# Token groups of 5, 7, 5, 7 in the routing, and a first room of 320 rows for expert 0 and 448 for expert 1

**Profile.** One profiled execution on the slowest core, in us unless ns is written; L12 is line 12 of the kernel. 1 busy time (PEld: TensorE's weight loads), 2 busy tenths in 40 slices (PEclk: granted clock), 3 DMA queues, 4 the chain that ended last, 5 costly groups with the idle time before them and its releaser, 6 DMA issues.

```text
span 1024.6 us, 15223 instructions
## 1 busy us (share of the span) xinstructions
PE 995.9 (97%) x6386; PEld 887.0 (87%) x6386; DVE 437.9 (43%) x854; ACT 339.6 (33%) x618; POOL 258.6 (25%) x158
## 2 busy tenths in 40 slices
PE   4999979999999999999999999999999999999998
PEld 3887869989999999999999998888888888888887
DVE  6889977222222322222222336534434344343332
ACT  6666633221121222222221225333333333333322
POOL 1003674203560706134160722201102011010000
PEclk9999989999999999999999999999999999999999
DMA  8998545421341323315041242101101011010000
GB/s 334 402 418 337 184 157 216 170 109 55 138 159 51 120 105 112 112 51 173 14 161 51 96 135 71 55 1 62 31 32 49 12 58 36 12 50 1 31 1 31
DMA packets 33484, 112.53 MB, mean 110 GB/s; under 512 B 4353, under 2 KB 17793, under 8 KB 28673
## 3 DMA queue, kind: packets, MB, share of 16 engines
q0 software_dynamic: 10032, 60.56, 16.5%
q1 hardware_dynamic: 23376, 50.91, 13.9%
HBM read 76.86 MB, written 34.60 MB: 109 GB/s over the span
## 4 chain that ended last, share of the span: by engine, by line
PE 89%; DVE 6%; issue 1%; POOL 1%; DMA 1%; ACT 1%; SPq 0%; DVEq 0%; ACTq 0%
PE bank L1099 22%; PE bank L1124 19%; PE bank L1149 19%; PE bank L1161 19%; PE bank L1081 2%; DVE ft L1306 1%; POOL expert_rows L540 1%; DVE am L1350 1%; PE bank L1120 1%; PE bank L1119 1%; PE bank L986 1%; PE bank L1037 1%; PE bank L1136 1%; PE bank L995 1%; DVE qk L1318 1%
## 5 line engine op out<-in xcount | busy, mean ns | idle before, releaser
L1099 PE MATMUL bank<-dxs,slots 128*128 128x448 f32 (+1 forms) x1152 | 245.2, 357 | 3.5 <-DVE dxs L1569 2.5
L1099 PEld LDWEIGHTS bank<-dxs,slots 128*128 128x128 f32 x1152 | 206.8, 189 | 13.5 <-issue 1.7
L1149 PE MATMUL bank<-dxs,slots 128*128 128x512 f32 x864 | 213.6, 392 | 0.2 <-DVE dxs L1792 0.2
L1577 DVE SCALAR_TENSOR_TENSOR g_lo<-bank,g_hi 128x384 fp32r<-128x384 f32 x128 | 71.4, 557 | 326.7 <-ACT g_hi L752 326.6
L1124 PE MATMUL bank<-slots,g_hi 128*128 128x384 f32 x768 | 196.1, 336 | 0.0
L1161 PE MATMUL bank<-g_hi,slots 128*128 128x512 f32 x576 | 192.7, 389 | 0.0
L1149 PEld LDWEIGHTS bank<-dxs,slots 128*128 128x128 f32 x864 | 160.6, 188 | 33.3 <-issue 0.6
L752 ACT ACTIVATE g_hi<-bank 128x384 fp32r<-128x384 f32 (+1 forms) x128 | 66.4, 519 | 355.9 <-PE bank L1120 189.2
L1124 PEld LDWEIGHTS bank<-slots,g_hi 128*128 128x128 f32 x768 | 139.6, 188 | 2.2
L1124 PE MATMUL bank<-slots,g_lo 128*128 128x384 f32 x384 | 128.9, 336 | 0.0
L1161 PEld LDWEIGHTS bank<-g_hi,slots 128*128 128x128 f32 x576 | 108.1, 188 | 22.4
(11 more groups left out here) (135 smaller groups left out, 894.9 us busy)
## 6 DMA issues: line engine op xcount, KB each, us to landing
raw_w<-w_all POOLq DMA_DIRECT2D x20, 1536.0 KB, 6.6
qk<-qk_t SPq DMA_DIRECT2D x11, 1024.0 KB, 9.4
expert_rows<-raw_w POOLq DMA_DIRECT2D x6, 1536.0 KB, 10.9
xg<-expert_rows SPq DMA_DIRECT2D x16, 576.0 KB, 4.2
expert_outs<-d_out SPq DMA_DIRECT2D x48, 192.0 KB, 2.0
vt<-v_pad SPq DMA_DIRECT2D x12, 512.0 KB, 11.5
ft<-f_t SPq DMA_DIRECT2D x11, 512.0 KB, 7.3
out<-d_out SPq DMA_DIRECT2D x18, 256.0 KB, 2.0
```

Source lines behind the costliest of these rows:

```text
L1099: done = mm(pDH[s % 2][:, 0:n], slots[:, at:at + P], x_part[:, i % 2, k, 0:n], start=q == 0 and k == 0, stop=q == 2 and k == DK - 1)
L1149: done = mm(pDH[s % 2][:, :], slots[:, at:at + P], x_part[:, b % 2, k, :], start=n == 0 and k == 0, stop=n == 2 and k == DK - 1)
L1577: done = vec.scalar_tensor_tensor(g_lo[:, s % 2, 0:whole], pDH[s % 2][:, 0:whole], 0.0, g_hi[:, s % 2, 0:whole].bitcast(F32), ALU.max, ALU ...
```

**Starting point.**

| what | value |
|---|---|
| median of 3 runs | 1026.91 us (1026.01 to 1027.81) |
| profiled execution | 1026.25 us, span 1024.6 us |
| TensorE matmul / weight load busy | 995.9 us (97%) / 887.0 us (87%) |
| VectorE / ScalarE / GpSimd busy | 437.9 / 339.6 / 258.6 us |
| chain that ended last | TensorE 89%, VectorE 6% |

**Reference program.**

```python
# 1: gated linear attention, B=4, H=8, S=768, head dim 48
for t in range(S):
    state = f[:, :, t, :, None] * state + np.einsum('bhd,bhe->bhde', k[:, :, t], v[:, :, t])
    y[:, :, t] = np.einsum('bhd,bhde->bhe', q[:, :, t], state)
# 2: mixture of experts over N=3072 tokens, D=384, E=8, F=1024
noisy = x @ w_gate + np.log1p(np.exp(x @ w_noise)) * noise
top2 = the two best experts of each token, with softmax weights top2_w
for e in range(E):
    h = np.maximum(x[mask] @ w1[e], 0.0)
    out[mask] += top2_w[mask, k, None] * (h @ w2[e])
# 3: dense layer, 384 -> 2048 -> 384
h = x @ w_in
out = (h - np.tanh(h)) @ w_out
```

**Patch.** The groups become (5, 7, 5, 7), and the tiles in which each step of the routing is done move with them. Expert 0's rooms become 320 and 512, closed behind two groups (12 tiles); expert 1 and all others get 448 and 384, and expert 1's first room is closed behind three groups (17 tiles). The rank products of the last group move from the start of step 1 to step 0, between the up product and the down product. The subtractions that make the low part of expert 0's weights move (three of the four; the fourth stays behind the attention). A row tile of 64 rows is always copied out by VectorE. The special order of VectorE's work in tile 19 is dropped.

```diff
-GROUPS = (8, 6, 4, 6)
+GROUPS = (5, 7, 5, 7)
-FIRST_AT = {8: (0,), 14: (1,), 20: (2,)}
-FIRST_REST_AT = {9: (0,), 15: (1,), 20: (2,)}
-SECOND_AT = {10: (0,), 16: (1,), 21: (2,)}
-SECOND_REST_AT = {11: (0,), 17: (1,), 21: (2,)}
-RANKS_AT = {12: (0,), 18: (1,), 22: (2,)}
-ROWS_AT = {13: (0,), 19: (1,), 22: (2,)}
+FIRST_AT = {6: (0,), 13: (1,), 18: (2,)}
+FIRST_REST_AT = {7: (0,), 14: (1,), 19: (2,)}
+SECOND_AT = {8: (0,), 14: (1,), 20: (2,)}
+SECOND_REST_AT = {9: (0,), 15: (1,), 20: (2,)}
+RANKS_AT = {10: (0,), 16: (1,), 21: (2,)}
+ROWS_AT = {11: (0,), 17: (1,), 21: (2,)}
-HELD_AT = 19
-FIRST_W_LOW = {21: (0,), 23: (1, 2)}
+FIRST_W_LOW = {22: (0, 1), 23: (2,)}
-PACE = {(0, 0): 14, (0, 2): 15, (0, 4): 16}
+PACE = {(0, 0): 13, (0, 2): 14, (0, 4): 15}
-EXTRA_STEPS = {0: 4, EARLY: 1}
+EXTRA_STEPS = {0: 4, EARLY: 1, EARLY + 1: 1}
-PIECES = (384, 448)
+PIECES = (448, 384)
+FIRST_PIECES = (320, 512)
-RANKS_STEP = 1
+RANKS_STEP = 0
-ROOMS = [(0, PIECES[0]), (PIECES[0], PIECES[1])]
+ROOMS = [[(0, n), (n, m)] for n, m in (FIRST_PIECES,) + (PIECES,) * (E - 1)]
+def on_dve(i, j):
+    return j % 2 == 1 or part_tile(PARTS[i][2], j)[1] == HALF
-    c[:, C_EARLY:C_EARLY + AHEAD] = PIECES[0]
+    c[:, C_EARLY] = FIRST_PIECES[0]
+    c[:, C_CLOSED], c[:, C_CLOSED + 1] = FIRST_PIECES[0], PIECES[0]
...
                 for c in steps:
                     s = i * FK + c
-                    if i == 0 and c == RANKS_STEP:
-                        ranks(LAST, LAST, pDX[0]).then_inc(rank_ps, 1)
                     if rows and i < LAST_PART and 0 <= c - rows_step(i) < M_TILES[i + 1]:
...
                         m_rows(i + 1, c - rows_step(i))
                     if c + 2 < FK or (rows and i < LAST_PART):
                         m_up_chunk(s + 2)
+                    if i == 0 and c == RANKS_STEP:
+                        ranks(LAST, LAST, pDX[0]).then_inc(rank_ps, 1)
                     m_down_chunk(s)
...
                 elif q == EARLY:
                     chain(vec.tensor_tensor(cnt[:, :], cnt[:, :], cst[:, C_EARLY:C_EARLY + E], ALU.max))
+                elif q == EARLY + 1:
+                    chain(vec.tensor_tensor(cnt[:, :], cnt[:, :], cst[:, C_CLOSED:C_CLOSED + E], ALU.max))
```

More of the change, by code:

```diff
@@ L67 @@
 MIX_STEPS = 3
-EXTRA_STEPS = {0: 4, EARLY: 1}
+EXTRA_STEPS = {0: 4, EARLY: 1, EARLY + 1: 1}
 LIMIT = 40.0
 EXP_CAP = 1.0e18
-PIECES = (384, 448)
+PIECES = (448, 384)
+FIRST_PIECES = (320, 512)
 CAP = sum(PIECES)
+assert CAP == sum(FIRST_PIECES)
 MORE = -(-(N + PIECES[1] - CAP) // P)
@@ L92 @@
 FIRST_X = 4
-RANKS_STEP = 1
+RANKS_STEP = 0
 QUARTER = FC // 4
-ROOMS = [(0, PIECES[0]), (PIECES[0], PIECES[1])]
+ROOMS = [[(0, n), (n, m)] for n, m in (FIRST_PIECES,) + (PIECES,) * (E - 1)]
 AHEAD = 2
-PARTS = [(e, *ROOMS[k]) for k in range(2) for e in range(AHEAD)] + [(e, *ROOMS[k]) for e in range(AHEAD, E) for k in range(2)]
+PARTS = [(e, *ROOMS[e][k]) for k in range(2) for e in range(AHEAD)] + [(e, *ROOMS[e][k]) for e in range(AHEAD, E) for k in range(2)]
 LAST_PART = len(PARTS) - 1
@@ L115 @@
 HALF = P // 2
-assert all(n % P in (0, HALF) for n in PIECES)
+assert all(n % P in (0, HALF) for n in PIECES + FIRST_PIECES)
 M_TILES = [part_tiles(n) for _, _, n in PARTS]
@@ L125 @@
 UNDER_OUT = OVERLAID + M_TILES[0] - GROUP_AT[LAST]
-assert M_TILES[0] == M_TILES[1] and UNDER_OUT > 0
+assert UNDER_OUT > 0
+def on_dve(i, j):
+    return j % 2 == 1 or part_tile(PARTS[i][2], j)[1] == HALF
 def y_done(i, j):
-    before = sum((m + 1 - j % 2) // 2 for m in M_TILES[:i])
-    return before + j // 2 + 1
+    return sum(on_dve(a, b) == on_dve(i, j) for a in range(i + 1) for b in range(M_TILES[a]) if (a, b) <= (i, j))
 def halves(i):
@@ L169 @@
 C_EARLY = C_OFF + E
-C_FIRST = C_EARLY + E
+C_CLOSED = C_EARLY + E
+C_FIRST = C_CLOSED + E
 SIZES = sorted(set(GROUPS))
@@ L496, in store_rows @@
                     row = e * CAP + off + first
-                    sp.wait_ge((m_y_act, m_y_dve)[j % 2], y_done(i, j))
+                    sp.wait_ge((m_y_act, m_y_dve)[on_dve(i, j)], y_done(i, j))
                     sp.dma_start(expert_outs[row:row + rows, :], d_out[0:rows, j, :]
@@ L554, in _ @@
                 scatter(q, q)
-            pool.wait_ge(xg_in[0], 16 * (1 + (PIECES[0] % P > 0)))
+            pool.wait_ge(xg_in[0], 16 * (1 + (PARTS[0][2] % P > 0)))
             for j in range(2):
@@ L798, in m_results @@
                     act.wait_ge(scattered_out, 2 * UNDER_OUT * 16)
-                for j in range(0, M_TILES[i], 2):
+                for j in range(M_TILES[i]):
+                    if on_dve(i, j):
+                        continue
                     act.wait_ge(m_y_ps, M_FIRST[i] + j + 1)
@@ L1112, in m_down_chunk @@
                     if c == 0 and i >= 1 and j < M_TILES[i - 1]:
-                        pe.wait_ge((m_y_act, m_y_dve)[j % 2], y_done(i - 1, j))
+                        pe.wait_ge((m_y_act, m_y_dve)[on_dve(i - 1, j)], y_done(i - 1, j))
                     first, rows = part_tile(n, j)
@@ L1356, in attention @@
                     scale_queries(1)
-                if odd and w + 2 < NU and i != HELD_AT:
+                if odd and w + 2 < NU:
                     scale_keys(w + 2)
@@ L1368, in attention @@
                         route_places(q, q)
[L1369 to L1373, removed]
+                if odd and w + 2 < NU:
                     scale_queries(w + 2)
-                elif i == HELD_AT + 1:
-                    scale_queries(w + 1)
                 if i >= 1:
@@ L1379, in attention @@
                 for q in ROWS_AT.get(i, ()):
-                    if i != HELD_AT:
-                        route_rows(q, q)
+                    route_rows(q, q)
                 for q in FIRST_AT.get(i, ()):
@@ L1691, in m_results @@
                     dve.wait_ge(scattered_mid, 2 * MIDDLE * 16)
-                for j in range(1, M_TILES[i], 2):
+                    dve.wait_ge(scattered_out, 2 * UNDER_OUT * 16)
+                for j in range(M_TILES[i]):
+                    if not on_dve(i, j):
+                        continue
                     dve.wait_ge(m_y_ps, M_FIRST[i] + j + 1)
@@ L1727, in _ @@
                     dve.wait_ge(again_pads, 3)
-                    vec.tensor_copy(cnt[:, :], cst[:, C_EARLY:C_EARLY + E])
+                    vec.tensor_copy(cnt[:, :], cst[:, C_CLOSED:C_CLOSED + E])
                     with dve.Fori(0, B) as g:
```

**After the run.** Change in run time: +0.16%.

The changed kernel takes 1029.48 us (median of 20 runs, 1028.44 to 1030.90) where the kernel before, run on the same chips, takes 1028.16 us (20 runs, 1025.32 to 1030.18): a ratio of 1.0016, 95% interval 1.0009 to 1.0023. It is slower by about 1.6 us by the ratio (1.3 by the medians); 3.3 us faster was forecast.

The account below looks back on a forecast made before the run. TensorE, 97% busy, was taken to set the time. The seam's -5 us, with +1.3 and +1.1 given back, was said to give about -2.8, plus a little from earlier routing: 3.3 us faster, 1023.6 us, range 1020.8 to 1027.2.

Parts of the forecast that it names:

- The gain at the seam: Between the 24 attention tiles and the first expert product: 4.0 us of TensorE idling and about 1 us of slow clock go.
- tile 22: Two low-part subtractions now sit ahead of the state update that the last tile's products need: 1 to 1.5 us given back.
- hardly anything makes TensorE wait in the expert products: In the expert products and the dense layer: TensorE sets the time, 97% busy over the span, with hardly any waits.
- The clock: From 143.6 to 153.2 us granted clock averages 0.66; removing part of this slow stretch wins about 1 us more.
- What was to be given back: Costs set against the seam's gain: 1 to 1.5 us in tile 22 and 1.1 us at expert 1's first part.
- Expert 1's first room, with four row tiles: Expert 1's first part, four row tiles instead of three: one more wait on the low-part subtraction, 1.1 us.
- The rank products in the first step: They wait for VectorE's choice before the first down product but release the next low halves earlier: about even.
- Its three terms, -5, 1.3 and 1.1: Seam gain of 5 us, tile 22's cost of 1.3, one more subtraction wait of 1.1; said to give about -2.8.
- a routing chain that ends earlier: Late routing: said to win a little, taking the sum from about -2.8 to 3.3 us faster.
- the unequal rooms: Expert 0's rooms: 320 + 512 for 384 + 448, matmul columns and number of down products the same in total.
- The named way to slower: Fourteen late scatters delay expert 0's second-room rows and tile 22 costs more: about 1029.5 us; slower had chance 0.13.

**Why the prediction was wrong.**

**The gain at the seam was right, and it was taken for the gain of the kernel.** The forecast was that the rows of expert 0 would be there when the attention ends, which would win about 5 us up to the first expert product, less 1.3 us in tile 22. That product started at 145.92 instead of 153.26 us; less the 1.04 us by which the profiled run began its first attention product sooner, that is 6.3 us, and 4.8 against a second trace of the kernel before (150.72). What failed is the next step: the forecast took it that hardly anything makes TensorE wait in the expert products, so that all that follows the first product would come forward with it. That held only while TensorE came late. The fourth up product started at 160.70 instead of 162.79 us.

**The main cause is the load of expert 1's weights.** GpSimd issues it behind the scatters of group 2. The change made that group five tiles (ten scatters) and routed it sooner, so that the load went out at 150.72 instead of 153.04 us, 2.3 us earlier. It lands at about 158 us; ScalarE's copy of these weights waits 10.3 us for it, the half of the second up product's result that ScalarE has to write stands behind the copy, and TensorE idles 6.4 us before the fourth up product. The kernel before stands at the same wall: in two traces its first product started at 153.26 and at 150.72, and its fourth at 162.79 and 162.71 us. Moving TensorE forward only lengthened the wait. With this load cut to 32 KB a half (expert 1 then works mostly with expert 0's weights) and the first half issued earlier, the changed kernel took 1020.60 us; the kernel before with the cut load took 1023.77. Those 3.2 us (3.4 in the traces) are about the forecast, and in the kernel as it is they do not show. The comparison is not quite like with like, since the kernel before had its load cut but not issued earlier; its trace with the cut load waits 0.31 us at this place, so little more was to be had there.

**The load costs the kernel before too.** With the load cut in both, and nothing else, the two kernels are level (1023.51 and 1023.77 us). With half of it issued earlier in both, the changed kernel took 1026.60 us and the kernel before 1024.24. So the gain of the seam shows only where the load is off the changed kernel's path altogether.

**It is the burst, and not one engine's order.** With ScalarE's copies moved two steps back, the fourth product ran at 154.72, but TensorE then stood 5.6 us at the transposes of expert 1's rows, and the time was 1029.96 us. Those rows, issued by another queue at 153.0 and 153.4 in two transfers, took 11.9 and 12.4 us to land, the second at 165.8, 0.1 us before the transposes start; with the weights cut to 32 KB either took 4.1. From 154 to 160 us of the changed kernel the DMA engines were full at 415 to 418 GB/s. The Trainium skill, "Trainium Kernel Development and Optimization", Key Constraints, says that DMAs issued from different queues run on the same 16 engines and interleave. The traces agree: 11.9 against 4.1 us for the same transfer.

**The clock was half right.** The slow stretch after the seam went (granted clock 0.66 from 143.6 to 153.2 before, 1.00 from 145 to 154 after), but the 6.4 us of idling made another one: 0.50 from 160 to 166 us. There nine products of 320 columns took 2.56 instead of 1.40 us, and the down products behind them 2.56 instead of 1.39: some 2.3 us. With the load cut and issued earlier TensorE did not idle there, and the clock was 1.00 from 142 to 180 us.

**What was to be given back came as priced.** Tile 22, with two subtractions ahead of the state, cost 1.47 us (1 to 1.5 forecast). Expert 1's first room, with four row tiles now instead of three, cost a wait of 1.12 us (1.1 forecast); the like wait at expert 0's second room grew from 1.17 to 1.55. The rank products in the first step were called about even; put back into the second step they gave 1028.81 us (ratio 1.0000, interval 0.9990 to 1.0009), about 1.6 us less by the ratios and hardly outside the noise.

**The sum itself was loose.** Its three terms, -5, 1.3 and 1.1, add up to -2.6 and not -2.8, and for the rest up to 3.3, put down to a routing chain that ends earlier, no row was given.

**A term left out: the unequal rooms are not free.** The sum took expert 0's 320 + 512 columns as equal to 384 + 448. A step (one up product and its down products) without transposes takes 3.12 us at 384 columns and 3.75 at 448 in the kernel before; after, 2.79 at 320 (3.04 less 0.25 of transposes) and 4.19 at 512. That is 0.11 us more in each of 8 steps, 0.9 us. The product of 320 columns is the odd one: 156 ns each, where 384 take 173 and 448 take 203, so that the last 64 columns off save 17 ns and not 30. The Trainium skill, "TensorE: Matmul & The Clock Gate", Back-to-back issue gap, gives the columns over 2.4 GHz plus 2.5 ns as the isolated gap of a product, and says that in a stream of weight loads and products both set the spacing. By that formula 64 columns would be worth 26.7 ns (an estimate from that page), and the 17 ns measured here from 384 to 320 columns do not follow it.

**The named way to slower did not come about.** The forecast had named 1029.5 us for the case that fourteen late scatters delay the rows of expert 0's second room; that 1029.48 was measured is luck, for they did not. Those rows were loaded at 185.88 us and took 4.5 us, so they had landed at about 190.4, and TensorE turned to them only at 199.06. With the load of expert 1's weights cut and issued earlier TensorE came there at 190.10, and its wait there was 0.93 us, no more than the 1.13 after and the 1.36 before.

From the fourth product on, the changed kernel needs 464.8 us to the dense layer, the kernel before 459.2 and 460.6 in its two traces. With the load out of the way the two need 462.0 and 459.6: 2.4 us are the change's own. The waits at the four-tile parts, the rooms, and work that the smaller first part puts off are of that size, but no run took them apart. Of the rest the slow clock after the wait is the larger part. So in the kernels as they are 2 us gained at the fourth product and 4.3 to 5.6 lost behind it make a loss of 2.2 to 3.5 us in the traces; the medians have 1.3, the ratio 1.6.

What stays open: the cut load takes 4 to 5 us off the kernel before, and its second trace shows 2.55 us of waiting and a slower clock around it. How often each of its runs meets which wait is not known from two traces, and both were of runs with a higher clock than most: 27 of 42 further runs had a mean clock of 0.990 or less, the traces 0.995 and 0.993. Why the changed kernel is the slower one when half of the load is issued earlier in both is not known either.

**What to carry to other kernels.**

When work is to start sooner, follow the next few instructions of each engine that feeds it and ask what each will wait for at the new time: a transfer that another queue issues behind its own work does not move with it. A wait of 1 us in a trace says how late the transfer is now, and not how late it will be; add the whole shift to it. Here 0.96 us of waiting, 7.3 us by which TensorE came sooner and 2.3 by which the load did would have forecast 6.0 us; 6.4 were measured. And take two traces of the kernel before where its runs spread over as much as is to be won.

**What the runs showed of the hardware.**

- One program's traces differ by more than the change was worth: the same wait was 0.96 us in one run and 2.55 us in another, the first expert product 2.5 us apart, the clock from 142 to 180 us 0.87 and 0.82.
- Of the ten runs with the load of half the weights issued earlier, the four with a mean clock of 0.998 or 1.000 over the span took 1023.5 to 1026.0 us, the three with 0.997 took 1026.5 to 1027.6, and the three with 0.995 took 1027.9 to 1028.7.
- At a granted clock of 1.00 a product of 320 columns cost 156 ns, 17 ns less than one of 384, where one of 384 cost 30 ns less than one of 448.
- 672 KB of rows issued about 2 us behind 3 MB of weights landed after 12.4 us, and after 4.1 us where the weights were cut to 64 KB.
